# Short products ahead of the first turn of r, and r u k of the first two units kept in rows of x

### What is the reference?

```python
# attention with a decaying state; r, k, v: (4, 8, 768, 48), w, u: (8, 48)
for t in range(S):
    kt, vt, rt = (k[:, :, t], v[:, :, t], r[:, :, t])
    cur = np.einsum('bhd,bhe->bhde', u[None] * kt, vt)
    y[:, :, t] = np.einsum('bhd,bhde->bhe', rt, state + cur)
    state = w[None, :, :, None] * state + np.einsum('bhd,bhe->bhde', kt, vt)
# x = y as (3072, 384) tokens; soft mixture of experts, phi: (384, 32), w1: (8, 384, 1024), w2: (8, 1024, 384)
logits = x @ phi
d = exp(logits - logits.max(0)); d /= d.sum(0) + 1e-9
slot_input = (d.T @ x).reshape(E, S_per_e, D)
slot_out[e] = np.maximum(slot_input[e] @ w1[e], 0.0) @ w2[e]
c = exp(logits - logits.max(1)); c /= c.sum(1) + 1e-9
x = c @ slot_out
# feed-forward layer, w_in: (384, 2048), w_out: (2048, 384)
h = x @ w_in
g = np.where(h > 0.0, h, np.exp(np.minimum(h, 0.0)) - 1.0)
return g @ w_out
```

### What does the change do?

TensorE runs 45 products of one row and one column (SHORT_PRODUCTS) behind its products of ones and ahead of the first turn of r. The products r u k of units 0 and 1 are written to the last two rows of x_sb (ruk_first) and no longer over r_raw; they begin with u times k, wait then for r, and no longer wait for the turns of r. SyncE waits for k of the first group before it issues k of the second. phi is loaded behind r of chunk 1's first group; the memset of x's last columns, which phi's load used to stand behind, moves behind the first k_nat, and the load of phi still waits for three memsets. ScalarE issues v of the first group behind the copy of half a table. The tile decay is gone: the state is multiplied by the broadcast power of w directly.

```diff
--- before.py
+++ after.py
@@ -113,7 +113,6 @@
         r_pair = place("r_pair", [P, 2, PAIRS, P], F32)
         state = place("state", [P, B, PAIRS, HP], F32)
         state_sum = place("state_sum", [P, PAIRS, D], F32)
-        decay = place("decay", [P, PAIRS, D], F32)
         bonus = place("bonus", [P, 2, H], F32)
         mask = place("mask", [P, 2, P], F32)
         wcol = place("wcol", [P, H], F32)
@@ -340,7 +339,8 @@
 
 
         LOADED = 3 * 16
-        DECAY_SET = 17
+        SHORT_PRODUCTS = 45
+        DECAY_SET = 16
         PE_TOP_T, PE_TOP_ROWS, PE_SLOT_IN, PE_DEN, PE_SLOT_T = range(1, 6)
         (D_TOP_ROW, D_FOLD_SHIFT, D_FOLD, D_DENCOLS, D_SLOT_PARTS, D_DENEPS, D_DENINV, D_SLOT_T,
          D_ROWW, D_ROWW_LATE, D_ROWHI, D_PARTHI, D_PARTLO) = range(1, 14)
@@ -377,6 +377,10 @@
             eng.dma_start(out[0:HP, 1, bs, :, 0:D], odd[t0 + HP:t0 + P]).then_inc(loaded[g], 16)
             eng.dma_start(out[HP:P, 1, bs, :, 0:D], odd[t0:t0 + HP]).then_inc(loaded[g], 16)
 
+        def ruk_first(un):
+
+            return x_sb[:, UNITS - 2 + un, 0:DM].rearrange("p (rev i d) -> p rev i d", rev=2, d=D)
+
 
         w_halves = [(slice(two * HP, two * HP + HP),
                      wcol[two * HP:two * HP + HP, :].rearrange("p (e two rev) -> p two rev e", two=2, rev=2)[:, two])
@@ -401,6 +405,13 @@
                 for e in experts:
                     sp.dma_start(w1_sb[:, e * KD + thirds.start:e * KD + thirds.stop, :], w1_dram[e][:, thirds, :]
                                  ).then_inc(w1_loaded, 16)
+
+            def load_phi():
+                sp.wait_ge(cleared, 3)
+                for half in range(2):
+                    for two in range(2):
+                        sp.dma_start(phi_sb[half * HP:half * HP + D, 2 * two:2 * two + 2], phi_rows[half, two]
+                                     ).then_inc(phi_loaded, 16)
 
             def load_chunk(c, first, last):
 
@@ -417,6 +428,8 @@
                         load_k(c + 1, g)
                         sp.wait_ge(r_turned, un + 2)
                         load_r(c + 1, g)
+                    if first and g == 0:
+                        load_phi()
                     if not first and not last:
                         load_w1([2 * (c - 1) + g], slice(0, 2))
                     if last and g == 0:
@@ -427,15 +440,11 @@
                 sp.dma_start(wcol[half * HP:half * HP + D, :], w_cols, allow_slow_non_contiguous=True
                              ).then_inc(w_loaded, 16)
             load_r(0, 0)
+            sp.wait_ge(k_loaded[0], LOADED)
             load_k(0, 1)
             load_r(0, 1)
             load_v(0, 1)
             load_w1(range(2), slice(2, KD))
-            sp.wait_ge(cleared, 3)
-            for half in range(2):
-                for two in range(2):
-                    sp.dma_start(phi_sb[half * HP:half * HP + D, 2 * two:2 * two + 2], phi_rows[half, two]
-                                 ).then_inc(phi_loaded, 16)
             attention(load_chunk)
 
             def load_w2(e):
@@ -518,7 +527,6 @@
             pool.memset(k_nat[:, :, :, D:HP], 0.0).then_inc(pads_set, 1)
             pool.memset(r_raw[:, :, 2:4, :, D:HP], 0.0).then_inc(pads_set, 1)
             pool.memset(state[:, :, :, D:HP], 0.0).then_inc(cleared, 1)
-            pool.memset(x_sb[:, :, DM:XW], 1.0).then_inc(cleared, 1)
 
             def k_to_nat(un):
 
@@ -543,14 +551,15 @@
             pool.wait_ge(u_loaded, 16)
             pool.wait_ge(k_loaded[0], LOADED)
             for un in range(2):
-                pool.wait_ge(r_turned, un + 1)
-                ruk = r_raw[:, :, un, :, 0:D]
-                pool.tensor_tensor(ruk, ruk, u_sets, ALU.mult).then_inc(ru_done, 1)
+                pool.tensor_tensor(ruk_first(un), k_raw[:, :, un], u_sets, ALU.mult).then_inc(ru_done, 1)
                 pool.wait_ge(ru_done, un + 1)
-                pool.tensor_tensor(ruk, ruk, k_raw[:, :, un], ALU.mult).then_inc(ruk_done, 1)
+                pool.wait_ge(r_loaded[0], LOADED)
+                pool.tensor_tensor(ruk_first(un), ruk_first(un), r_raw[:, :, un, :, 0:D], ALU.mult).then_inc(ruk_done, 1)
             pool.wait_ge(table_ready, 1)
             pool.wait_ge(k_scaled, 1)
             k_to_nat(0)
+
+            pool.memset(x_sb[:, :, DM:XW], 1.0).then_inc(cleared, 1)
 
             def scale_chunk(c, first, last):
                 for b in range(B):
@@ -564,7 +573,8 @@
                         pool.wait_ge(state_summed, un + 1)
                         if not first:
                             pool.wait_ge(inter_done, un - B + 1)
-                        pool.tensor_tensor(state[:, b, :, 0:D], state_sum[:, :, :], decay[:, :, :], ALU.mult
+                        pool.tensor_tensor(state[:, b, :, 0:D], state_sum[:, :, :],
+                                           wpow[:, 7, 0, :].unsqueeze(2).broadcast_to([P, PAIRS, D]), ALU.mult
                                            ).then_inc(state_ready, 1)
 
             attention(scale_chunk)
@@ -597,6 +607,11 @@
             for i, n in ((2, 4), (3, 4), (6, 2), (5, 2)):
                 pe.matmul(banks[i][:, 0:n * P].rearrange("p (n t) -> p n t", n=n), ones[:, :],
                           ones[:, :].unsqueeze(1).broadcast_to([P, n, P]), start=True, stop=True)
+
+
+
+            for _ in range(SHORT_PRODUCTS):
+                pe.matmul(ps_warm[0:1, 0:1], ones[:, 0:1], ones[:, 0:1], start=True, stop=True)
 
             def turn(turned, nat, last_pairs):
                 for a in range(PAIRS):
@@ -1079,15 +1094,12 @@
             dve.wait_ge(k_turned, 1)
             dve.tensor_tensor(k_pair[:, 0].rearrange("p a (s t) -> p s a t", s=2), ps_k_first,
                               tables_T[:, 1, :, :].rearrange("p a (s t) -> p s a t", s=2), ALU.mult).then_inc(k_ready, 1)
-            bonus_of(0, r_raw[:, :, 0, :, 0:D])
+            bonus_of(0, ruk_first(0))
             dve.wait_ge(table_ready, 1)
             dve.tensor_tensor(k_nat[:, 1, :, 0:D].rearrange("p (rev i) d -> p rev i d", rev=2), k_raw[:, :, 1],
                               k_table[:, :, :].rearrange("p (rev i) d -> p rev i d", rev=2), ALU.mult).then_inc(k_scaled, 1)
             r_to_sbuf(1, banks[7])
-            dve.wait_ge(powers, 16)
-            dve.tensor_copy(decay[:, :, :], wpow[:, 7, 0, :].unsqueeze(2).broadcast_to([P, PAIRS, D])
-                            ).then_inc(powers, 1)
-            bonus_of(1, r_raw[:, :, 1, :, 0:D])
+            bonus_of(1, ruk_first(1))
             masked(0, 0, 0)
             masked(0, 0, 1)
 
@@ -1298,9 +1310,9 @@
             for rows, cols in w_halves:
                 m = act.copy(wpow[rows, 0, 0, :].rearrange("p (rev e) -> p rev e", rev=2), cols)
             m.then_inc(w_copied, 1)
-            load(act, v_sb, v_dram, 0, 0, v_loaded)
             act.wait_ge(powers, 15)
             act.copy(tables_T[:, 1, 2:PAIRS, 0:HP], tables_T[:, 1, 2:PAIRS, HP:P]).then_inc(table_swapped, 1)
+            load(act, v_sb, v_dram, 0, 0, v_loaded)
             act.wait_ge(table_turned, 1)
             act.copy(k_table[:, :, :], ps_tab[:, :, 0:D]).then_inc(table_ready, 1)
             diagonals(0, 0, 0)
```

### What does the profiler show before the change?

The page is one execution under the profiler, slowest core; times in us unless marked ns, Lnnn a source line. Parts: engine busy times, 40 slices in busy tenths (PEclk is TensorE's granted clock), DMA queues, the critical chain, the costliest instruction groups (busy, mean ns, idle before and its releaser), DMA issues.

```text
span 390.4 us, 11438 instructions
## 1 busy us (share of the span) xinstructions
PE 375.1 (96%) x4373; PEld 333.6 (85%) x4373; DVE 266.9 (68%) x513; ACT 219.3 (56%) x498; POOL 105.8 (27%) x136
## 2 busy tenths in 40 slices
PE   6898999999889999999999999999999999999996
PEld 3787888988775454589999999999999999999996
DVE  3787678887766620799867767667777667776671
ACT  2796778787782131678564446444644464455441
POOL 5897878777640000455200000000000000000000
DMA  8998899999999999920020002000200020002002
GB/s 169 220 171 156 219 238 236 230 234 249 210 359 427 426 431 406 372 59 2 0 83 1 2 0 81 0 0 0 81 0 0 0 81 0 0 0 82 1 3 81
DMA packets 87280, 51.80 MB, mean 133 GB/s; under 512 B 77776, under 2 KB 83024, under 8 KB 85200
## 3 DMA queue, kind: packets, MB, share of 16 engines
q1 hardware_dynamic: 82816, 50.26, 43.3%
q10 hardware_dynamic: 4432, 1.11, 1.4%
HBM read 45.86 MB, written 4.72 MB: 130 GB/s over the span
## 4 chain that ended last, share of the span: by engine, by line
PE 74%; DMA 10%; SPq 7%; POOL 3%; ACT 3%; issue 2%; DVE 1%; POOLq 0%; DVEq 0%; ACTq 0%
PE psum L976 17%; PE psum L978 17%; PE psum L977 17%; PE psum L911 6%; DMA w_out_raw<-in_moe_w_out_dram 4%; SPq L376 3%; PE psum L826 3%; PE psum L603 3%; DMA r_raw<-in_r_dram 2%; PE psum L686 2%; PE psum L643 2%; SPq L377 2%; PE psum L667 1%; DMA v_sb<-in_v_dram 1%; SPq L378 1%
## 5 line engine op out<-in xcount | busy, mean ns | idle before, releaser
L978 PE MATMUL psum<-w_out_hi,elu_lo 128*128 128x384 f32 x372 | 125.8, 338 | 0.0
L976 PE MATMUL psum<-w_out_hi,elu_hi 128*128 128x384 f32 x372 | 125.7, 338 | 0.0
L977 PE MATMUL psum<-w_out_lo,elu_hi 128*128 128x384 f32 x372 | 125.3, 337 | 0.0
L1403 ACT ACTIVATE exp_h<-psum 128x512 f32<-128x512 f32 x96 | 57.6, 600 | 97.9 <-PE psum L911 97.8
L1249 DVE SCALAR_TENSOR_TENSOR elu<-psum,neg_part 128x512 f32<-128x512 f32 x96 | 66.3, 690 | 57.3 <-ACT neg_part L1390 57.3
L977 PEld LDWEIGHTS psum<-w_out_lo,elu_hi 128*128 128x128 f32 x372 | 69.8, 188 | 3.8
L976 PEld LDWEIGHTS psum<-w_out_hi,elu_hi 128*128 128x128 f32 x372 | 70.4, 189 | 0.0
L978 PEld LDWEIGHTS psum<-w_out_hi,elu_lo 128*128 128x128 f32 x372 | 69.9, 188 | 0.0
L1241 DVE TENSOR_TENSOR elu_lo<-elu,elu_hi 128x512 fp32r<-128x512 f32 x96 | 66.3, 691 | 0.6
L1390 ACT ACTIVATE neg_part<-exp_h 128x512 f32<-128x512 f32 x96 | 60.1, 627 | 1.7 <-DVE elu L1249 1.3
L1283 ACT ACTIVATE scores<-ident_wide,bonus 128x128 f32<-128x128 f32 x192 | 58.7, 390 | 3.2 <-DVE bonus L1028 3.2
(11 more groups left out here) (156 smaller groups left out, 406.9 us busy)
## 6 DMA issues: line engine op xcount, KB each, us to landing
w<-in_moe_w_dram SPq DMA_DIRECT2D x8, 1536.0 KB, 13.3
w_sb<-in_moe_w_dram SPq DMA_DIRECT2D x8, 1024.0 KB, 5.9
out_dram<-out_sb SPq DMA_DIRECT2D x24, 192.0 KB, 1.9
w_sb<-in_moe_w_dram SPq DMA_DIRECT2D x8, 512.0 KB, 6.3
w_out_raw<-in_moe_w_out_dram SPq DMA_DIRECT2D x4, 768.0 KB, 16.3
r_raw<-in_r_dram SPq DMA_DIRECT2D x12, 192.0 KB, 3.2
r_raw<-in_r_dram SPq DMA_DIRECT2D x24, 96.0 KB, 3.5
w_in_sb<-in_moe_w_in_dram SPq DMA_DIRECT2D x1, 2304.0 KB, 18.7
```

The lines of the kernel that those rows point to most:

```text
L976: pe.matmul(acc, hi, w_out_hi[:, f, :], start=(f == 0), stop=False)
L977: pe.matmul(acc, hi, w_out_lo[:, f, :], start=False, stop=False)
L978: m = pe.matmul(acc, lo, w_out_hi[:, f, :], start=False, stop=(f == KF2 - 1))
L1403: act.activation(exp_h[:, f % 2, :], banks[4 + f % RING][:, :], ACT.Exp).then_inc(exp_done, 1)
```

### How fast was the old version?

| what | us |
|---|---|
| time, median of 3 runs | 393.62 (393.57 to 394.31) |
| profiled execution, its own time | 392.11 |
| its span in the trace | 390.4 |
| TensorE busy | 375.1 (96%) |
| VectorE busy | 266.9 (68%) |
| ScalarE busy | 219.3 (56%) |
| GpSimd busy | 105.8 (27%) |
| bytes moved by DMA | 51.80 MB |

### Did it help?

The kernel now needs 1.2% more time.

| | before | changed |
|---|---|---|
| time, median of 5 | 393.62 us (392.43 to 394.54) | 398.07 us (396.75 to 405.17) |
| profiled execution, its own time | 392.11 us | 396.75 us |
| its span in the trace | 390.4 us | 395.0 us |
| ratio to the kernel before, 95% interval | | 1.0121 [1.0066, 1.0176] |
| product of k_nat and v of unit 0 starts | 14.87 us | 15.92 us |

One execution of the changed kernel, 405.17 us, was disturbed and is not in the ratio. Of the four that are, one took 402.36 us; the other three average 397.3 us, 0.9% above the kernel before.

What follows compares the result with a forecast made beforehand. It took the load queue to bound the kernel from about 58 to 160 us, then matmuls. Gains at the head, less delays, moved the key-value product from 14.9 to about 13.2: 1.6 us off 393.6, so 392.0 us, range 390.7 to 393.8.

Steps and rivals of the forecast that it cites:

- 45 short products, at 21 ns, about 0.95 us: At the head on TensorE: the short products, sized like the 64x48 ones, take about 0.95 us before its turns.
- 8.1 to 8.5: At the head: the time in us at which TensorE was to start its turns, behind the short products.
- the sum: At the head: gains and delays together move unit 0's key-value product from 14.9 to about 13.2, 1.6 us.
- the forecast 13.2: At the head: the time in us at which unit 0's key-value product was to start, instead of 14.9.
- Phi no longer stands ahead of k of chunk 1, which helps: In the load queue: phi, 2.9 us of it, no longer precedes k of chunk 1; a help given no size.
- The engines keep the shift: After the head: the 1.6 us shift persists, with TensorE at 94% between 20 and 60 us.
- leave 4 us: After the head: the DMA engines, at 90%, have 4 us of room.
- The way to the other side that was named: Units 0 to 2 held up by late loads, about 1 us against now: 394.6 us; chance of slower 0.13.
- one chain: From about 58 us waits run over the load queue to w_out's last piece at 160 us; then matmuls set the end.

### Why was the prediction wrong?

It forecast 392.0 us, 1.6 us faster; the kernel takes 398.07 us, ratio 1.0121. **Two parts of the change cause the loss: the 45 short products, which cost 0.7 to 1.1%, and, less surely, the new place of phi's load, 0.3 to 0.7%.** With the short products taken out the ratio was 1.0055, with phi put back 1.0065, with both 0.9988 [0.9952, 1.0024]. The short products alone in the kernel before gave 1.0106 [1.0057, 1.0155], phi moved alone 1.0032 [0.9993, 1.0071].

- **"45 short products, at 21 ns, about 0.95 us": mis-sized.** They took 2.39 us. The row behind the 21 ns counts 32 records for 16 products: a float32 product leaves two. So 45 products are 90 records, at 26.6 ns each. That holds the first turn of r until 9.14 us, where 8.1 to 8.5 was forecast; without the short products it began at 7.73. The Trainium skill, in TensorE: Matmul & The Clock Gate (Wait — 56ns, not 53.3ns?), gives about 25 ns from start to start as the least for a matmul however few its columns. The 26.6 ns of the trace agrees, but the 32 records of turning k take 0.67 us in the kernel before, 20.9 ns each, which is below it.
- **The clock was not in the sum.** Behind the short products TensorE was granted half of its clock, 0.50 between 10 and 12 us. Turning k, the second turn of r, turning the table and two products of ones took 3.7 us from first to last instead of 2.1. The table reached ScalarE at 12.71 us (10.95 before), and the key-value product of unit 0 started at 15.92, not at the forecast 13.2. All three kernels profiled with short products show this stretch; the five without show none at the head. Nine products of 128 columns in about the same time, 2.2 us, kept the clock full. The engine's row reads busy either way: 2.00 of 2.00 us. The Trainium skill says on the same page (What's actually happening) that the default is the throttled state and that activity releases it. The traces don't show such a default: the granted clock reads 1.00 from the first window on (0 to 2 us), in which TensorE is idle to 1.72 us.
- **"Phi no longer stands ahead of k of chunk 1, which helps": it made a hole in the loads.** k of chunk 1 did go out sooner, at 15.39 instead of 17.62 us. But phi costs its queue 1.9 to 3.0 us for 48 KB wherever it stands. Before, 1 MB of w1 had just been issued and filled the DMA engines meanwhile, share 0.94. Now k and r of half a chunk stand ahead of it, the engines drained to 0.14 between 24 and 26 us, and v of chunk 1 went out at 25.03 instead of 21.42. Phi put back closed the hole (0.93); phi moved alone in the kernel before opened it (0.23). What the hole costs is less sure than that it is there: 0.67 ± 0.5 points with the rest of the change in place, and alone not to be told from no change. The path from the hole to the end isn't shown either. In both traces with the hole but without short products its lag is gone by 100 us (0.2 us sooner to 0.35 us later than before).
- **"The engines keep the shift", "leave 4 us": wrong even where the product came sooner.** Without short products and with phi where it was, the key-value product came at 13.18 us, and the kernel took 393.41 us against 393.59. That 13.18 is the forecast's 13.2 is partly luck: the forecast had the short products in it, and without them but with phi moved the product came at 13.64. The loads did not follow: they went out within 0.3 us of before at 17, 24 and 42 us. In this kernel the free 10% of the DMA engines was not room that an earlier product could claim. The queue reached w1 at 13.37 us (13.46 before) and phi at 14.51 (14.61), and k of chunk 1 stands behind them. Shifts of this size are near the limit of what one execution can show: with phi moved alone the queue is the same as before up to w1, and reached it at 12.60 us. Whether holding k of the second group back from 4.01 to 6.14 us took the gain was not tried.
- **The way to the other side that was named**, v of unit 0 or k of units 2 and 3 landing too late, is not what happened at the key-value product of unit 0: GpSimd had its k_nat done at 14.9 us, and TensorE was busy with products of ones, which stand ahead in its queue, until the product began at 15.9.
- **From the head to the end** the forecast had one chain, the queue of loads up to the last piece of w_out, and a shift that runs through it. Loads are on the changed kernel's chain from 64 to 110 us, but behind 133 us it runs over TensorE's products, and no load of w_out is on it. And the lag is not handed on unchanged. The table gives, for one execution of each kernel, how much later than in the kernel before SyncE issues a load (in us; a minus is sooner):

| kernel | k, chunk 1 | k, chunk 2 | k, chunk 3 | k, chunk 5 | w2 | w_in | first store |
|---|---|---|---|---|---|---|---|
| issued in the kernel before at | 24.63 | 42.01 | 60.46 | 97.56 | 114.12 | 139.18 | 200.61 |
| the changed kernel | 2.3 | 1.1 | 1.9 | 3.9 | 4.1 | 5.5 | 4.6 |
| without short products | 0.3 | -0.3 | -0.1 | 0.2 | -1.7 | 2.7 | 2.7 |
| phi put back | -0.5 | 1.4 | 1.4 | 0.0 | -0.4 | 1.4 | 0.6 |
| both put back | -0.3 | 0.0 | -0.5 | -0.1 | 0.3 | 0.3 | 2.2 |
| phi moved alone | 0.6 | -0.3 | 2.0 | 0.8 | -0.9 | 2.0 | 1.1 |
| short products alone | -0.3 | 2.3 | 2.5 | 2.5 | 2.3 | 1.0 | 4.0 |

(k is that of the chunk's second group.) Only the changed kernel and the one with the short products alone are more than 1 us late at w2. The kernel with both parts put back, whose median is that of before, ends 2.2 us late in this execution: so much do single executions differ. That the short products and phi cost time is shown by the runs; by which way an early shift of 1 to 2 us becomes the 4.6 us at the end is not. The feed-forward stage adds nothing to it: its steady part, from 170.83 us before and 175.47 in the changed kernel, takes 219.6 and 219.5 us to the end.

In the profiled execution of the changed kernel there is a second half-clock stretch, 115 to 119 us. TensorE stands still ahead of it for 1.42 us in the middle of a run of products, waiting for nothing that the trace shows:

```profile
115.03 0.49 PE L658 MATMUL psum<-r_pair,k_pair 48*64 48x128 f32 x14 [1.42 <-issue]
```

The window behind it (granted clock 0.50, DMA share 1.04):

```profile
116.00:118.00 2.00, 2.00 (x15) 1.88 (x12) 1.60 (x3) 1.72 (x4) 0.00 (x0) 0.50 1.04 418
```

The kernel before has a standstill of 1.38 us and keeps its clock:

```profile
35.30 0.56 PE L686 MATMUL psum<-scores,v_sb 64*64 64x128 f32 x15 [1.38 <-issue]
```

A stretch like the changed kernel's also stands in the profiled executions without short products (behind 1.87 us, at 115 to 119 us) and with phi put back (behind 1.03 us, at 111 to 115 us), so it isn't theirs alone. It is partly chance: of the kernel before, 15 of 28 executions had a mean clock of 0.999 or more, and the other 13, at 0.995 or 0.996, took 1.4 us more on average. But it may be commoner with short products: the stretch at the head alone leaves a mean of 0.996, and 15 of the 18 executions with short products were at 0.991 or less, so had at least one more. How much of the 1.2% such later falls add is open.

### What carries over to other kernels?

Before filling a wait of TensorE with products, count their records and not only the products, and take only as many as end before the awaited data can come. Then look at the granted clock behind them, not at the busy time: here 45 products of one column left it at half, and 9 of 128 columns in about the same time left it full. Loads of few bytes take their queue about as long as larger ones; behind a large load the DMA engines had work meanwhile, and elsewhere they ran dry. An earlier compute step need not move anything: here one that came 1.7 us sooner changed neither the issue times of the loads at 17, 24 and 42 us nor the time. And a lag seen at one point of one trace is no cost yet: here a lag of 2.0 us at 60 us had shrunk to 0.35 us at 100 us. What a part costs was read from many executions with and without it.

### What did the runs show of the hardware?

- 45 products of one column and one row in float32: 90 records, 2.39 us, 53 ns a product, and then half clock for about 3.4 us, from 0.4 to 0.8 us after their end. In the kernel before TensorE did nothing for 1.56 us in the same place (to 8.67 us) and kept its clock.
- Four loads of 12 KB took SyncE's queue from 1.85 to 2.99 us in the eight kernels, 0.5 to 0.75 each, as long as many a load of 192 KB (0.4 to 0.6 us, but up to 2.9 for some); two of 512 KB took 1.10 us, once 1.74.
- TensorE can stand still for 0.9 to 2.4 us between two products with no wait that the trace shows; there are 15 such places in the eight traces, at least one in each. Behind four of them (1.03 to 1.87 us) the granted clock fell to 0.50; behind the other eleven, the longest of 2.43 us among them, it did not.
